# Second MoE: later experts in units of one tile instead of two

## The edit

Only rank 0 keeps units of two tiles. From rank 1 on a unit is one tile: its first layer is still 256 columns wide, but only the first 128 are multiplied on, and TensorE goes tile, first layer of the next unit, tile. There ScalarE rectifies the next unit ahead of fetching the folded weights of the one after. VectorE has a loop of its own for such units, which counts for the missing tile itself. As the tiles now lie without gaps, a table gives the first column of every unit, the number of columns of the sorting tables falls from 42 to 36, and the bounds are worked out by other small instructions, three of them ahead of the point where the experts are known.

```diff
-MAXU = TT // 2 + NE + 1
-MAXT = 2 * MAXU
+MAXU = TT + NE + 2
+MAXT = TT + NE + 4
...
+                at = first_column(u)
+                pair = (rank < 1) * 1
+                with pool.Fori(0, 1 + pair * (tiles > j * 2 + 1)) as i:
+                    done = tile0 + j + pair * j + i
...
-                if i == 1 and fc % 2:
+                if (i == 1 or alone) and fc % 2:
                     mm.then_inc(y_quarter, 1)
-            if i == 0:
+            if i == 0 and not alone:
                 mm.then_inc(y_first, 1)
...
                 with pe.Fori(0, units) as j:
-                    unit_products(first + j, rank, *halves_of(rank))
+                    tile(first + j, 0, rank, *halves_of(rank), alone=True)
+                    hidden(first + j + 1)
...
-        def next_unit(u, ahead):
+        def next_unit(u, ahead, alone=False):
 
             turned_out(u + 1)
+            if alone:
+                for q in range(4):
+                    relu(u + 1, q)
 
             act.wait_ge(hid_done, u * 4 + 8)
             act.sem_inc(act_passed, 1)
             fetch(ahead)
-            for q in range(4):
-                relu(u + 1, q)
+            if not alone:
+                for q in range(4):
+                    relu(u + 1, q)
...
+        v.scalar_tensor_tensor(lead[:], order[:], 1.0, act[:], ALU.is_equal, ALU.mult)
...
+        v.scalar_tensor_tensor(pairs[:], nt[:, 0, :], 2.0, lead[:], ALU.mult, ALU.mult)
...
+        v.tensor_tensor(spans[:], pairs[:], nt[:, 1, :], ALU.max)
...
-        v.tensor_tensor_scan(upto[:, 1, :], keep[:, 0, 1:1 + NE], nt[:, 1, :], 0.0, ALU.mult, ALU.add)
-        step(v.tensor_tensor_scan(upto[:, 0, :], keep[:, 0, 1:1 + NE], nt[:, 0, :], 0.0, ALU.mult, ALU.add))
-        step(v.tensor_tensor(begin[:], upto[:], nt[:], ALU.subtract))
-        step(v.scalar_tensor_tensor(base[:], begin[:, 0, :], float(2 * P), Rp, ALU.mult, ALU.add))
+        step(v.tensor_tensor_scan(upto[:, 2, :], keep[:, 0, 1:1 + NE], spans[:], 0.0, ALU.mult, ALU.add))
+        step(v.tensor_tensor(begin[:, 2, :], upto[:, 2, :], spans[:], ALU.subtract))
+        step(v.scalar_tensor_tensor(base[:], begin[:, 2, :], float(P), Rp, ALU.mult, ALU.add))
...
+        def alone(u, at, done):
+
+            with dve.If(done > 0):
+                dve.wait_ge(stored, done * 16)
+                dve.sem_inc(dve_passed, 1)
+            dve.sem_inc(row_free, 1)
+            dve.wait_ge(y_quarter, u * 4 + 8)
+            dve.sem_inc(dve_passed, 1)
+            v.tensor_scalar(Ysb, Yq[0][:], gate_s[:, bass.ds(column(at), 1)], None, ALU.mult).then_inc(y_scaled, 1)
+            for q in range(4):
+                low(u + 1, q)
+
+            dve.wait_ge(y_scaled, u * 2 + 3)
+            dve.sem_inc(y_scaled, 1)
+            dve.sem_inc(row_free, 1)
...
+            with dve.If(rank > 0):
+                with dve.Fori(0, units) as j:
                     u = first + j
-                    scaled(u, 0, tile0 + j * 2)
-                    for q in range(3):
-                        low(u + 1, q)
-                    scaled(u, 1, tile0 + j * 2 + 1)
-                    low(u + 1, 3)
+                    alone(u, pairs_of_0 + u, tile0 + j)
```

More of the change, by code:

```diff
@@ L1256, in top1_moe @@
     rt = sb(st, "rt", [1, 3, NE], I32)
-    tr = sb(st, "tr", [1, MAXU], I32)
+    tr = sb(st, "tr", [1, 2, MAXU], I32)
     Gst = sb(st, "Gst", [P, F], F32R)
@@ L1288, in top1_moe @@
     nt = sb(st, "nt", [P, 2, NE])
-    upto = sb(st, "upto", [P, 2, NE])
-    begin = sb(st, "begin", [P, 2, NE])
+    upto = sb(st, "upto", [P, 3, NE])
+    begin = sb(st, "begin", [P, 3, NE])
+    lead = sb(st, "lead", [P, NE])
+    pairs = sb(st, "pairs", [P, NE])
+    spans = sb(st, "spans", [P, NE])
+    twice = sb(st, "twice", [1, 1])
     base = sb(st, "base", [P, NE])
@@ L1304, in top1_moe @@
     past = sb(st, "past", [1, MAXU, NE])
-    tr_f = sb(st, "tr_f", [1, MAXU])
+    tr_f = sb(st, "tr_f", [1, 2, MAXU])
     F1 = sb(st, "F1", [P, TT, 2])
@@ L1400, in plan @@
     def plan(eng, r):
[L1402 to L1406, removed]
+        word = eng.value_load(rt[0:1, 1, bass.ds(rank_at(r), 1)], min_val=0, max_val=(1 << 22) - 1)
+        return ((word & 31).with_bounds(min_val=1, max_val=TT),
+                ((word >> 5) & 63).with_bounds(min_val=0, max_val=MAXU - 3),
+                ((word >> 11) & 31).with_bounds(min_val=1, max_val=TT),
+                (word >> 16).with_bounds(min_val=0, max_val=TT + NE - 2))
     def count(eng):
@@ L1489, in gather @@
                 index = src1[:]
-                nc.gpsimd.tensor_copy(src1[:], src_i[:, bass.ds(column(u * 2), 2)]).then_inc(src_copied, 1)
+                nc.gpsimd.tensor_copy(src1[:], src_i[:, bass.ds(first_column(u), 2)]).then_inc(src_copied, 1)
                 pool.wait_ge(src_copied, u - 1)
@@ L1498, in gather, with first_column @@
                                              ).then_inc(gathered, 16)
+        def first_column(u):
+            return pool.value_load(tr[0:1, 1, bass.ds(unit(u), 1)], min_val=0, max_val=MAXT - 2)
         gather(0, 0)
@@ L1514, in _ @@
                     gather(u + 2, u + 2)
-                with pool.Fori(0, 1 + (tiles > j * 2 + 1)) as i:
-                    done = tile0 + j * 2 + i
+                at = first_column(u)
+                pair = (rank < 1) * 1
+                with pool.Fori(0, 1 + pair * (tiles > j * 2 + 1)) as i:
+                    done = tile0 + j + pair * j + i
                     pool.wait_ge(row_free, u * 2 + i + 1)
                     pool.sem_inc(pool_step, 1)
-                    nc.gpsimd.tensor_copy(dst1[:], dst_i[:, bass.ds(column(u * 2 + i), 1)]).then_inc(dst_copied, 1)
+                    nc.gpsimd.tensor_copy(dst1[:], dst_i[:, bass.ds(column(at + i), 1)]).then_inc(dst_copied, 1)
                     pool.wait_ge(dst_copied, done + 1)
@@ L1623, in fold_sums, with tile @@
                           Gpart[:, half, :], start=True, stop=True).then_inc(g_done, 1)
-        def tile(u, i, rank, high, low, between=None):
+        def tile(u, i, rank, high, low, between=None, alone=False):
             pe.wait_ge(y_scaled, u * 2 + (i + 1))
@@ L1751, in expert @@
         def expert(u):
-            return act.value_load(tr[0:1, bass.ds(unit(u), 1)], min_val=0, max_val=NE - 1)
+            return act.value_load(tr[0:1, 0, bass.ds(unit(u), 1)], min_val=0, max_val=NE - 1)
         def fetch(e):
@@ L1785, in _ @@
         act.wait_ge(rt_ready, 1)
-        e1, e2 = [act.value_load(tr[0:1, i:i + 1], min_val=0, max_val=NE - 1) for i in (1, 2)]
+        e1, e2 = [act.value_load(tr[0:1, 0, i:i + 1], min_val=0, max_val=NE - 1) for i in (1, 2)]
         act.wait_ge(g_low, used * 2 + (used < 2) * 2)
@@ L1820, in _ @@
             high_in_place(1, ch)
[L1821 to L1825, removed]
+        units = plan(act, 0)[0]
+        with act.If(units > 1):
+            with act.Fori(1, units) as u:
+                next_unit(u, expert(u + 2))
+        rank_done(0, units)
+        with act.If(used > 1):
+            with act.Fori(1, used) as rank:
+                units, first = plan(act, rank)[0:2]
+                with act.Fori(0, units) as j:
                     u = first + j
-                    next_unit(u, expert(u + 2))
-            rank_done(rank, first + units)
+                    next_unit(u, expert(u + 2), alone=True)
+                rank_done(rank, first + units)
     def route_dve(dve):
@@ L1957, in route_dve @@
         v.tensor_scalar(src_i[:], Sp[:, 0:MAXT], -1.0, 0.0, ALU.add, ALU.max).then_inc(src_ready, 1)
+        v.tensor_reduce(twice[:], pairs[0:1, :], AX, ALU.add)
+        step(v.scalar_tensor_tensor(nt[:, 0, :], pairs[:], -0.5, spans[:], ALU.mult, ALU.add))
+        v.tensor_tensor_scan(upto[:, 1, :], keep[:, 0, 1:1 + NE], nt[:, 1, :], 0.0, ALU.mult, ALU.add)
+        step(v.tensor_tensor_scan(upto[:, 0, :], keep[:, 0, 1:1 + NE], nt[:, 0, :], 0.0, ALU.mult, ALU.add))
+        step(v.tensor_tensor(begin[:, 0:2, :], upto[:, 0:2, :], nt[:], ALU.subtract))
         step(v.scalar_tensor_tensor(word[:], begin[0:1, 1, :], 32.0, nt[0:1, 1, :], ALU.mult, ALU.add))
-        step(v.scalar_tensor_tensor(word[:], word[:], 32.0, begin[0:1, 0, :], ALU.mult, ALU.add))
-        step(v.scalar_tensor_tensor(word[:], word[:], 16.0, nt[0:1, 0, :], ALU.mult, ALU.add))
+        step(v.scalar_tensor_tensor(word[:], word[:], 64.0, begin[0:1, 0, :], ALU.mult, ALU.add))
+        step(v.scalar_tensor_tensor(word[:], word[:], 32.0, nt[0:1, 0, :], ALU.mult, ALU.add))
+        v.tensor_scalar(tr_f[:, 1, :], col[0:1, 0:MAXU], 2.0, twice[:, 0:1], ALU.mult, ALU.min)
         v.tensor_tensor(pick[:, 1], sel[:], word[:].unsqueeze(1).to_broadcast([1, NE, NE]), ALU.mult)
@@ L1969, in route_dve @@
         v.tensor_copy(rt[:, 1, :], picked[:, 1, :])
-        v.tensor_copy(rt[:, 2, 1:3], upto[0:1, :, NE - 1])
-        step(v.tensor_reduce(tr_f[:], past[:], AX, ALU.add))
-        v.tensor_scalar(tr[:], tr_f[:], float(NE - 1), None, ALU.min).then_inc(rt_ready, 1)
```

(22 more changed lines are left out.)

## The computation

```python
# x: 3072 tokens x 512; 8 experts, w1 512 x 1024, w2 1024 x 512
logits = x @ w_gate
expert_idx = np.argmax(logits, axis=1)
probs = softmax(logits)
gate_w = probs[np.arange(N), expert_idx]
for e in range(E):
    mask = expert_idx == e
    if not mask.any():
        continue
    h = np.maximum(x[mask] @ w1[e], 0.0)
    out[mask] = gate_w[mask, None] * (h @ w2[e])
```

## Where the time went without the edit

| | |
|---|---|
| median of 3 runs | 438.51 us (438.42 to 438.53) |
| span of the profiled execution | 435.7 us |
| TensorE busy | 420.3 us (96%) |
| VectorE busy | 237.0 us (54%) |
| ScalarE busy | 210.1 us (48%) |
| GpSimd busy | 207.4 us (48%) |
| DMA, mean | 204 GB/s |

### Its profile

The page is one execution under the profiler, slowest core; times in us unless marked ns, Lnnn a source line. Parts: engine busy times, 40 slices in busy tenths (PEclk is TensorE's granted clock), DMA queues, the critical chain, the costliest instruction groups (busy, mean ns, idle before and its releaser), DMA issues.

```text
span 435.7 us, 9356 instructions
## 1 busy us (share of the span) xinstructions
PE 420.3 (96%) x3024; PEld 351.4 (81%) x3025; DVE 237.0 (54%) x789; ACT 210.1 (48%) x416; POOL 207.4 (48%) x213
## 2 busy tenths in 40 slices
PE   8999999999999999998979998999999999999995
PEld 6899999999999998653325967688888888888884
DVE  6667767777776776556200778583333332333333
ACT  3888778778888864322010025382333333333233
POOL 5999999999999920010001021244333334444320
PEclk9999999999999999999998999999999999999999
DMA  7856989899976279479996479411111111111110
GB/s 223 298 222 256 408 339 418 328 348 358 358 252 244 90 263 387 169 244 372 386 388 208 110 285 345 162 56 60 60 54 46 50 60 60 60 57 40 55 53 6
DMA packets 29110, 89.08 MB, mean 204 GB/s; under 512 B 3408, under 2 KB 5968, under 8 KB 29072
## 3 DMA queue, kind: packets, MB, share of 16 engines
q1 hardware_dynamic: 25456, 78.47, 48.6%
q0 software_dynamic: 3296, 9.70, 7.0%
q10 hardware_dynamic: 320, 0.42, 0.4%
HBM read 80.72 MB, written 8.13 MB: 204 GB/s over the span
## 4 chain that ended last, share of the span: by engine, by line
PE 73%; DMA 10%; POOL 7%; DVE 4%; issue 2%; ACT 2%; SPq 0%; DVEq 0%; POOLq 0%; ACTq 0%
PE O L466 12%; PE Yq L1637 11%; PE Yq L1638 10%; PE Yq L1639 10%; PE PT L448 6%; DMA ext<-in_moe_w 5%; POOL kl L401 4%; PE S L439 3%; PE S L438 3%; POOL qs L397 3%; PE Gp L1568 3%; PE XTp L914 3%; DMA w2h<-in_moe_w 2%; PE Lp L1003 2%; DMA k_raw<-in_k 2%
## 5 line engine op out<-in xcount | busy, mean ns | idle before, releaser
L543 ACT ACTIVATE shared<-shared,nm 128x256 f32<-128x256 f32 (+1 forms) x192 | 83.7, 484 | 29.8 <-DVE nm L656 29.5
L466 PE MATMUL O<-V,PTs 128*128 128x65 f32 x704 | 90.1, 269 | 0.3 <-ACT PTs L579 0.3
L466 PEld LDWEIGHTS O<-V,PTs 128*128 128x128 f32 x704 | 86.5, 191 | 1.5 <-issue 1.0
L656 DVE CUSTOM_DVE_ANT_0 shared<-S,TA 128x256 f32<-128x256 f32 (+1 forms) x192 | 68.7, 396 | 34.4 <-PE S L439 32.3
L1637 PE MATMUL Yq<-w2h,hh 128*128 x208 | 83.0, 399 | 0.4 <-issue 0.4
L1638 PE MATMUL Yq<-w2l,hh 128*128 x208 | 81.2, 390 | 0.0
L1639 PE MATMUL Yq<-w2h,hl 128*128 x208 | 81.1, 390 | 0.0
L401 POOL TENSOR_TENSOR kl<-k_raw,kh 128x816 fp32r<-128x816 f32 x30 | 58.0, 1932 | 4.7 <-ACT kh L558 2.7
L1939 DVE SCALAR_TENSOR_TENSOR hl<-Gp,hh 128x512 fp32r<-128x512 f32 x56 | 38.1, 688 | 39.8 <-ACT hh L1749 35.7
L397 POOL TENSOR_TENSOR qs<-q_raw,qs 64x768 fp32r<-64x768 f32 x30 | 54.7, 1824 | 2.4
L448 PE MATMUL PT<-ident,shared 128*128 128x128 f32 x352 | 54.9, 275 | 0.5 <-ACT shared L543 0.5
(11 more groups left out here) (246 smaller groups left out, 562.5 us busy)
## 6 DMA issues: line engine op xcount, KB each, us to landing
mem<-in_moe_w SPq DMA_DIRECT2D x9, 2048.0 KB, 10.8
ext<-in_moe_w SPq DMA_DIRECT2D x6, 2048.0 KB, 15.4
V<-in_v SPq DMA_DIRECT2D x16, 715.0 KB, 6.4
k_raw<-in_k SPq DMA_DIRECT2D x13, 816.0 KB, 6.4
q_raw<-in_q SPq DMA_DIRECT2D x13, 768.0 KB, 4.4
xmem<-in_moe_w SPq DMA_DIRECT2D x2, 2048.0 KB, 8.5
w2h<-in_moe_w SPq DMA_DIRECT2D x1, 2048.0 KB
w2l<-in_moe_w SPq DMA_DIRECT2D x1, 2048.0 KB, 15.8
```

What stands on the lines that cost most here:

```text
L466: mm = pe.matmul(O[grp % 2][:, at:at + VC], PTs[:, par, (h * kbs + kb) * P:(h * kbs + kb + 1) * P], V[buf][:, h, vb, :], start=(n == 0), s ...
L543: nc.scalar.activation(Pb[:, par, h, 0:width(g)], Pb[:, par, h, 0:width(g)], ACT.Exp, bias=nm[:, par, h:h + 1], scale=-1.0).then_inc(exp_d ...
L656: v.tensor_tensor_reduce(Pb[:, par, h, 0:w], S[par][h][:, 0:w], tab, -SCALE, HUGE, ALU.add, ALU.min, nm[:, par, h:h + 1]).then_inc(biased, 1)
```

## A guess before measuring

The prediction took the second MoE as bound by TensorE. With the empty tile gone, the end came 3.3 us sooner, less some 0.2 us for added VectorE instructions: in sum -3.1 us, 435.4 us, range 434.3 to 436.9.

## Timing with the edit

Run time stayed within half a per cent, down by 0.25%.

The changed kernel takes 437.44 us (median of 18 runs, 435.87 to 438.59), the kernel before 438.41 us beside it (18 runs, 437.7 to 439.36). The ratio is 0.9975, with a 95% interval of 0.9964 to 0.9986. The forecast was 435.4 us, with a range of 434.3 to 436.9 us.

A forecast was written before the change was run, and what follows sets the result against it.

The forecast's parts named there:

- One tile in the second expert: Second MoE: no instruction fetched from 290 to 420 us, read as one tile, so no pair is split.
- what follows the last scatter: End of kernel: the end hangs on the last store, data until about 429.1 us; end 3.3 us sooner.
- the 2.8 us allowed: Last store: GpSimd issues from 426.3 to 427.3 us, and the data are allowed until about 429.1 us.
- The routing: Ahead of the first expert's number: three additional small VectorE instructions, less one scan, cost some 0.2 us.
- The slack that the prediction gave the later instructions: VectorE's small instructions after those ahead of the first expert's number: they have slack; no cost was given for them.
- The other side: Second expert with five tiles or more: each pair split costs 3.1 us, two give 441.6 us; slower by over 0.2%: 0.09.

The follow-up runs named there:

- the tile alone: Kernel before, its routing kept, with only the empty tile of the last unit gone; 437.29 us against 438.41 us, ratio 0.9988 (0.9964 to 1.0013).

## Review

### Why the prediction was wrong on the size and right on the direction

**The measured outcome and its main cause.** The kernel became 1.0 us faster, and 3.1 us had been forecast. In the traces, VectorE's last instruction came 4.6 us sooner behind the scaling of the last unit's first tile (3.15 us in place of 7.75 us), as the empty tile was gone. 2.5 us of this were given back at once, because the end no longer hung on VectorE but on the last scatter and on GpSimd behind it: from that scaling to the end it is 8.87 us with the scatter and 6.36 us with the scatter left out, and 11.02 us before the change.

**One tile in the second expert: right.** Code was fetched only after 420 us, near the end, and this was read as one tile. The changed kernel runs its lone-tile loop once, multiplies 25 tiles in place of 26, and keeps the pace elsewhere: from the first scaled tile to the last unit's first one, 142.0 us in both.

**The step that failed: what follows the last scatter.** The prediction saw that the end would hang on the last scatter, and took the 3.3 us that had followed VectorE's last instruction as what follows any last event. It does not: behind the landing of the last scatter the span goes on for 5.0 us (5.00 to 5.06 us in all six traces that end so), and for 3.0 to 3.3 us behind VectorE where VectorE is last (five traces). The difference is GpSimd's closing DRAIN of 4.49 us, which starts once the scatter has landed; in the kernel before it ended at 433.3 us, out of sight. With the last scatter taken out of the changed kernel, the kernel took 434.85 us. The landing itself took 2.2 us, less than the 2.8 us allowed, though 3.9 us in another trace. From the scaling of the last stored tile, the prediction has 1.64 + 2.8 + 3.3 = 7.7 us, and the trace 1.64 + 2.2 + 5.0 = 8.84 us (8.87 us before rounding). The gain at the end is 11.02 - 8.87 = 2.15 us in place of 3.3 us. Over four traces of each ending, one of them with the slow landing, the means are 10.84 and 9.29 us, a gain of 1.55 us. The tile removed alone, with the routing as before, has much the same tail (9.07 us) and 437.29 us.

**The routing: 0.4 us in place of 0.2 us, where the clock does not fall.** From the last soft-MoE logits to the first scaled tile the undisturbed traces have 44.18 and 44.02 us with the old routing and 44.58, 44.54 and 44.42 us with the new one. The added small instructions ahead of the expert's number cost 0.24 us in the first pair of traces (it is written 8.91 us behind the logits before and 9.15 us after), which is what the prediction had put there. What reached the tiles came by a path that it did not have: TensorE's wait for the second expert's first-layer weights ended 0.40 us later behind the logits (34.40 in place of 34.00 us). Their load was issued 23.41 us behind the logits in both, and let TensorE start 10.99 us after its issue in place of 10.59 us; why it took longer, and whether the 0.24 us are a part of it, no run separates. The slack that the prediction gave the later instructions was there: behind that wait both kernels need 10.18 us to the first scaled tile.

**What was not in the sum: the early stretch.** Ahead of all changed code, TensorE waits for soft-MoE weight loads and may go on at the lower clock for a while. In the first pair of traces this cost the changed kernel 1.03 us (238.46 and 239.49 us to the last soft-MoE logits). The tail, the routing and this give -2.15 + 0.40 + 1.03 = -0.72 us, against -0.74 us between the two spans (434.94 and 435.68 us). So in that pair the three terms account for the result, and without the early stretch it would be about -1.8 us. Two things weaken this as an account of the medians. The first trace of the kernel before was a fast one: in 25 further executions of that kernel the median span was 436.7 us (435.5 us in the 18 of the changed kernel), and only three of the 25 had 435.7 us or less. And the clock differs between executions of the same kernel: of those 25, the 13 with a mean granted clock of 0.995 span 435.7 to 436.9 us, and the seven with 0.988 to 0.992 span 437.3 to 438.1 us. With the mean tails, 1.55 us of gain less 0.4 us of routing gives about -1.15 us, near the -1.0 us of the medians with no early stretch at all.

Whether a part of the early stretch belongs to the change stays open. Three traces of the old code (one of them with tables cut from 42 to 36 columns) have these logits at 237.88 to 238.87 us, and three of the changed kernel at 239.35 to 239.85 us. The changed kernel with its tables back at 42 columns came to 238.62 us, so the code alone does not do it; the old code with 36 columns came to 238.87 us, within what executions differ by; and two series of the very same kernel of before differ by 0.14%. The clock is not all of it either: without the last scatter the changed kernel ran this stretch at the full clock (1.00), and the logits came at 239.61 us all the same, as a load let TensorE start at 230.52 us, against 229.00 us before. A price for the whole routing above 0.4 us is not excluded: with the new routing and the old tiles the kernel took 439.01 us against 438.41 us, and the interval of that ratio reaches to 1.0035. It was not tried to take the wait itself away.

**The other side.** Five or more tiles in the second expert would have split pairs; the data have one, and this did not come up. The range, up to 436.9 us, was 0.5 us too low. The mis-sized end and routing, 1.1 us and 0.2 us, bring the forecast of 435.4 us to 436.7 us, still inside it; it had no room for a slower landing or for stretches that the change does not touch.

### What to carry to other kernels

Taking work from the end gains only down to what it hid: add up the last store's scaling, issue, landing and the closing instruction of the engine that waits for it, and take each from an event of the same kind, for the exit behind one engine is not the exit behind another (3.0 to 3.3 us behind VectorE and 5.0 us behind the last landing here). Before a change of 1 us is credited, cut several traces of each kernel at a point ahead of the changed code and at one behind it. What differs ahead of it is not the mechanism that the change was made for, and falls of the clock can move from one side of a cut to the other. With loop bounds that come from data, the fetching of code and the count of stores can tell how often a loop will run, as they did here.

### What the runs showed that was not expected

- The landing of one small scatter, 80 packets with 0.02 MB in all, took 2.2 us in three traces of the changed kernel's form, 2.4 and 2.7 us in two others, and 3.9 us in a sixth, and all of it showed in the time. The Trainium skill, "DMA: Bandwidth & Descriptors", in the section on the anatomy of one DMA, says that the fixed cost of a transfer lies mostly in the receipt of its last write, and that this can be long where the target is HBM. The trace of the changed kernel does not agree: the packets ran from 1.56 to 1.90 us behind the issue, so only 0.3 us of the 2.2 us lay behind the last of them. In the slow case the last packet ended 2.92 us behind the issue and the landing came 1.0 us later; that this part is the receipt no run here shows.
- In the eleven traces the clock falls in different places behind the same wait for the same load. In the changed kernel the 16 matmuls behind the wait took 3.64 us; in the one with the tile alone they took 1.92 us at full clock, and the clock fell there only later (0.93 in 260 to 285 us). The waits were 3.47 and 3.38 us. These are windows of the kernel with the tile alone (columns as in the windows above):

```profile
225.00:240.00 15.00, 10.15 (x87) 5.96 (x79) 1.11 (x4) 0.58 (x1) 1.69 (x1) 1.00 0.72 252
240.00:260.00 20.00, 18.67 (x151) 15.78 (x150) 14.38 (x48) 2.12 (x4) 3.08 (x3) 1.00 0.61 210
260.00:285.00 25.00, 24.17 (x139) 18.84 (x138) 16.87 (x36) 11.20 (x19) 4.20 (x7) 0.93 0.63 222
```
